# MoE1 as three float32r products, and part of its convolution inside the attention

## The diff under test

x, w_val, w_out and the gated values are split in a high and a low float32r part, and each float32 product becomes three (high by high, low weight by high, high weight by low, or the same for the output). The high products of the first four value tiles come before their low ones. Steps of the convolution and its first tap are issued inside the attention for half of the tiles. qq and kk have one buffer each in place of two, and the loads of a step go ahead of those of v and of the hot rows, except in step 0, where v and the hot rows go first. The carried expert is scanned in twelve tiles side by side and the tiles are joined by a second scan of twelve. The router's logits are summed between the value tiles. Tiles of SBUF are placed anew (not shown).

```diff
@@ -61,6 +61,15 @@
 EVEN_INVERSE_AT = 6
 ODD_SHARE_AT = 2
 EVEN_SHARE_AT = 8
+TAP_AT = 6
+X_HI_ORDER = (0, 2, 4, 6, 1, 3, 5, 7)
+X_HI_AT = {0: (4, 6), 2: (1, 3, 5)}
+X_LO_AT = {2: (2, 4), 4: (6,)}
+GATED_LO_POOL = (14, 15)
+GATED_LO_LAG = 6
+CONV_AT = (8, 10)
+CONV_AT_END = (0, 2)
+CONV_EARLY = 4
 CHOICES_AT = {2: (0, 1, 2), 4: (3, 4)}
 WEIGH_AT = (0, 2)
 ONEHOT_AT = 6
@@ -68,8 +77,8 @@
 LOGITS_TURN_AT = 0
 
 CARRY_AT = 1
-EXPERTS_AT = 4
-RANKS_AT = 5
+EXPERTS_AT = 2
+RANKS_AT = 3
 IDLE_TURNS = 60
 
...
@@ -367,15 +402,14 @@
                 sp.dma_start(qk[r][:, :, :], heads(qkT, n).rearrange("a p s -> p a s")).then_inc(qk_in[r], 16)
 
             def load_twice(n):
-                r = n % 2
-                if n == 2:
+                if n == 1:
                     for a in range(2):
                         sp.wait_ge(first_lo[a], 2)
-                if n > 2:
-                    sp.wait_ge(q_split, 2 * (n - 2))
-                    sp.wait_ge(k_split, 2 * (n - 2))
-                sp.dma_start(qq[r][:, :, :], heads(qqT, n).rearrange("a p s -> p a s")).then_inc(qq_in[r], 16)
-                sp.dma_start(kk[r][:, :, :], heads(kkT, n).rearrange("a p s -> p a s")).then_inc(kk_in[r], 16)
+                if n > 1:
+                    sp.wait_ge(q_split, 2 * (n - 1))
+                    sp.wait_ge(k_split, 2 * (n - 1))
+                sp.dma_start(qq[:, :, :], heads(qqT, n).rearrange("a p s -> p a s")).then_inc(qq_in, 16)
+                sp.dma_start(kk[:, :, :], heads(kkT, n).rearrange("a p s -> p a s")).then_inc(kk_in, 16)
 
             def load_v(n):
                 r = n % 2
@@ -405,15 +439,17 @@
             sp.dma_start(w_outT_sb[:, :, :], w_outT.rearrange("(c p) n -> p c n", p=P)).then_inc(gate_weights_in, 16)
             sp.wait_ge(gate_w_zero, 1)
             sp.dma_start(gate_w[:, :, 0:NE + 1], gates.rearrange("(c p) k -> p c k", p=P)).then_inc(gate_weights_in, 16)
+            load_v(0)
+            sp.dma_start(conv_sb[:, :, :], conv_wT.rearrange("(c p) k -> p c k", p=P)).then_inc(conv_in, 16)
+            place_hot(0)
             load_twice(1)
-            load_v(0)
             for n in range(STEPS):
-                place_hot(n)
                 if n + 2 < STEPS:
                     load_qk(n + 2)
                     load_twice(n + 2)
                 if n + 1 < STEPS:
                     load_v(n + 1)
+                    place_hot(n + 1)
 
             def load_w1(e, r):
 
...
             load_w2(0)
-            load_w1(0, 0)
             sp.wait_ge(blank_ready, 2)
             for n in range(NBLK + 2):
                 sp.dma_start(scattered[n * P:(n + 1) * P, :], blank[:, :]).then_inc(blanked, 16)
-            sp.wait_ge(carryT_copied, 1)
-            for i in range(2):
-                sp.dma_start(carry_line[0:1, i, :], carry_rows[i * TT:(i + 1) * TT, :]).then_inc(line_in, 16)
-            sp.wait_ge(line_ready, 1)
-            sp.dma_start(expert_rows[:, :], expert_line[:, :]).then_inc(rows_of_line, 16)
+            sp.wait_ge(val_ready, 4 * CT)
+            load_w1(0, 0)
 
             sp.wait_ge(y_ready, TT)
             sp.wait_ge(lo_split, PARTS)
...
+            pool.wait_ge(k_split, 2 * (STEPS - 1))
+            pool.wait_ge(w_val_in, 16)
+            pool.tensor_scalar(w_val_hi[:, :, :], w_val_sb[:, :, :], 1.0, 1.0, ALU.mult, ALU.mult).then_inc(w_val_split, 1)
+            pool.wait_ge(w_val_split, 1)
+
+            pool.tensor_tensor(w_val_lo[:, :, :], w_val_sb[:, :, :], w_val_hi[:, :, :].bitcast(F32),
+                               ALU.subtract).then_inc(w_val_split, 1)
             pool.wait_ge(x_ready, 2 * STEPS)
+            pool.wait_ge(w_out_in, 16)
...
+                pool.tensor_tensor(gated_lo[:, c, b, half(g)], gate[:, c, b, half(g)],
+                                   gated_hi[:, c, b, half(g)].bitcast(F32), ALU.subtract).then_inc(gated_lo_pool, 1)
             pool.wait_ge(blank_ready, 3)
             pool.wait_ge(blanked, 16 * (NBLK + 2))
             pool.wait_ge(rows_ready, 1)
...
+            def tap(n):
+
+                c, b = n // B, n % B
+                if n == 0:
+                    act.wait_ge(const_pool, 6)
+                    act.wait_ge(conv_in, 16)
+                act.wait_ge(x_ready, 2 * (n + 1))
+                act.activation(gate[:, c, b, :], xT[:, c, b, 0:S], ACT.Copy,
+                               scale=conv_sb[:, c, 0:1]).then_inc(tap_ready, 1)
+
+            def high_x(n):
+                c, b = n // B, n % B
+                act.wait_ge(s_ready, ALL_UNITS)
+                act.wait_ge(x_ready, 2 * (n + 1))
+                act.activation(x_hi[:, c, b, :], xT[:, c, b, PAD:], ACT.Copy).then_inc(x_hi_ready, 1)
+
             def copy_shares(k):
                 act.wait_ge(shares_ready, k + 1)
...
                         copy_left(w - TURN_LAG)
+                    if w == ALL_UNITS:
+                        high_x(0)
+                        high_x(2)
                     if w < ALL_UNITS:
...
-            act.wait_ge(weights_in, 16 * 3)
-            act.wait_ge(x_ready, 2 * STEPS)
-
-            def tap(c, b):
-
-                act.activation(gate[:, c, b, :], xT[:, c, b, 0:S], ACT.Copy,
-                               scale=conv_sb[:, c, 0:1]).then_inc(tap_ready, 1)
+                if n == STEPS:
+                    for m in X_HI_AT.get(i, ()):
+                        high_x(m)
+                if i == TAP_AT and n > 0:
+                    if n == STEPS:
+                        high_x(STEPS - 1)
+                    tap(n - 1)
 
             def sigmoid_of(n):
                 c, b = n // B, n % B
                 act.wait_ge(conv_ready, n + 1)
                 act.activation(gate[:, c, b, :], gate[:, c, b, :], ACT.Sigmoid).then_inc(gate_ready, 1)
 
-            tap(0, 0)
-            for n in range(CT * B):
-                if n + 1 < CT * B:
-                    tap((n + 1) // B, (n + 1) % B)
+            def high_gated(n):
+
+                c, b, g = n // 4, n // 2 % 2, n % 2
+                act.wait_ge(gated, n + 1)
+                act.wait_ge(conv_ready, 2 * c + b + 1)
+                act.activation(gated_hi[:, c, b, half(g)], gate[:, c, b, half(g)], ACT.Copy).then_inc(gated_hi_ready, 1)
+
+            act.wait_ge(x_lo_ready, 8)
+            for n in range(B):
                 sigmoid_of(n)
+            for n in range(4 * CT):
+                high_gated(n)
+                if n % 2 == 1 and n // 2 + B < CT * B:
+                    sigmoid_of(n // 2 + B)
 
             def split_hi(r, i):
...
+
+                pe.wait_ge(gated, 4 * (m + 1))
+                if m == 0:
+                    pe.wait_ge(out_gates_copied, 1)
+                    pe.wait_ge(x_ready, 2 * STEPS)
+                for q in range(4):
+                    mm = pe.matmul(banks[4][q * BLK:(q + 1) * BLK, 0:HALF], out_gates[:, m, :],
+                                   gate[:, m, q // 2, half(q % 2)], start=(m == 0), stop=(m == CT - 1),
+                                   skip_group_check=True)
+                mm.then_inc(logits_part, 1)
+
+            def value_high(n):
+                m, b, g = n // 4, n // 2 % 2, n % 2
+                if m == 0 and g == 0:
+                    pe.wait_ge(x_hi_ready, 4 * (b + 1))
+                if n >= 4:
+                    pe.wait_ge(gated, n - 3)
+                into = banks[n % 4][:, 0:HALF]
+                for c in range(CT):
+                    pe.matmul(into, w_val_hi[:, c, m * P:(m + 1) * P], x_hi[:, c, b, half(g)],
+                              start=(c == 0), stop=False)
+                    pe.matmul(into, w_val_lo[:, c, m * P:(m + 1) * P], x_hi[:, c, b, half(g)],
+                              start=False, stop=False)
+
+            def value_low(n):
+                m, b, g = n // 4, n // 2 % 2, n % 2
+                if m == 0 and g == 0:
+                    pe.wait_ge(x_lo_ready, 4 * (b + 1))
+                for c in range(CT):
+                    mm = pe.matmul(banks[n % 4][:, 0:HALF], w_val_hi[:, c, m * P:(m + 1) * P], x_lo[:, c, b, half(g)],
+                                   start=False, stop=(c == CT - 1))
+                mm.then_inc(val_ready, 1)
+
+
+            for n in range(4):
+                value_high(n)
+            for n in range(4):
+                value_low(n)
...
 
             def y_tile(t):
                 b, s = t // T, (t % T) * P
+                q = t // 3
                 if t == 0:
-                    pe.wait_ge(gated, 4 * CT)
+                    pe.wait_ge(w_out_split, 1 + CT)
+                if t % 3 == 0:
+                    pe.wait_ge(gated_hi_ready, 4 * CT - 3 + q)
                 if t >= 4:
                     pe.wait_ge(y_copied, t - 3)
                 for c in range(CT):
-                    mm = pe.matmul(banks[t % 4], gate[:, c, b, s:s + P], w_out_sb[:, c, :],
-                                   start=(c == 0), stop=(c == CT - 1))
```

(203 more changed lines are left out.)

91 lines of the change are left out of this document (35 added, 56 removed).

## The program it belongs to

```python
gate_pre = np.zeros((B, S, D))
for k in range(5):
    gate_pre += conv_w[k][None, None, :] * xp[:, k:k + S, :]
gate = 1.0 / (1.0 + np.exp(-gate_pre))
val = x @ w_val                              # (1536, 512) @ (512, 512)
return gate * val @ w_out                    # (1536, 512) @ (512, 512)

logits = np.einsum('bsd,de->bse', x, w_gate)                # MoE2
for s in range(S):
    fresh_e = int(np.argmax(logits[b, s]))
    if s == 0 or local_gate[b, s] < 0.5:
        e = fresh_e
    else:
        e = prev_e if prev_e >= 0 else fresh_e
    prev_e = e
    out[b, s] = p[e] * (np.maximum(x[b, s] @ w1[e], 0.0) @ w2[e])
```

## The kernel as it stood

| | |
|---|---|
| median of three runs | 574.16 us (574.09 to 577.31) |
| the profiled execution, its own time | 576.82 us |
| its span in the trace | 575.1 us |
| TensorE, busy | 546.1 us (95%) |
| VectorE, busy | 353.5 us (61%) |
| ScalarE, busy | 273.5 us (48%) |
| GpSimd, busy | 129.7 us (23%) |
| L1126, step of the convolution, 128x768 | 32 of them, mean 1017 ns |
| L1141, gate product, 128x384 | 16 of them, mean 0.55 us |
| L785, first scores, wait for kA<-hot by DMA | 2.5 us |
| last product of the attention ends | 258.1 us |
| last output tile of MoE1 ends | 346.7 us |
| granted clock of TensorE | 0.99 |

### Profiler output for the unedited kernel

One profiled execution on the slowest core, in us unless ns is written; L12 is line 12 of the kernel. 1 busy time (PEld: TensorE's weight loads), 2 busy tenths in 40 slices (PEclk: granted clock), 3 DMA queues, 4 the chain that ended last, 5 costly groups with the idle time before them and its releaser, 6 DMA issues.

```text
span 575.1 us, 10050 instructions
## 1 busy us (share of the span) xinstructions
PE 546.1 (95%) x3372; PEld 420.9 (73%) x3373; DVE 353.5 (61%) x649; ACT 273.5 (48%) x481; POOL 129.7 (23%) x133
## 2 busy tenths in 40 slices
PE   3789999999999999989999998999999999999994
PEld 1776767677777777745554447999999999999994
DVE  6486868686868687649982510555556547555551
ACT  3466767676767677644324110333334435333330
POOL 1727272727272720000000070010000000000100
PEclk9989999999999999999999998999999999999998
DMA  8905050505050105007930044616383274745641
GB/s 307 344 2 193 27 193 29 193 27 193 29 193 29 29 28 175 2 1 258 309 112 1 2 183 175 210 47 227 129 260 101 78 269 152 217 172 187 223 152 33
DMA packets 34427, 78.96 MB, mean 137 GB/s; under 512 B 4787, under 2 KB 6871, under 8 KB 34392
## 3 DMA queue, kind: packets, MB, share of 16 engines
q1 hardware_dynamic: 29464, 67.29, 35.1%
q0 software_dynamic: 2240, 6.31, 2.9%
q10 hardware_dynamic: 2688, 4.93, 2.7%
HBM read 63.52 MB, written 12.88 MB: 133 GB/s over the span
## 4 chain that ended last, share of the span: by engine, by line
PE 89%; DMA 4%; issue 2%; DVE 2%; ACT 2%; POOL 0%; SPq 0%; ACTq 0%; POOLq 0%; DVEq 0%
PE sq L953 20%; PE pv L814 12%; PE misc L796 11%; PE pv L965 5%; PE pv L966 5%; PE pv L970 5%; PE sq L885 4%; PE sq L872 4%; PE st L872 4%; PE st L885 3%; PE sq L785 3%; PE st L786 3%; PE st L785 3%; PE sq L786 3%; DMA qk<-in_qkT 2%
## 5 line engine op out<-in xcount | busy, mean ns | idle before, releaser
L953 PEld LDWEIGHTS sq<-rowsT,w_sb 128*128 128x128 f32 x1024 | 118.4, 194 | 2.8 <-DVE rowsT L1227 1.5
L953 PE MATMUL sq<-rowsT,w_sb 128*128 128x128 f32 x1024 | 118.6, 277 | 1.3 <-DVE rowsT L1227 1.3
L603 ACT ACTIVATE prob<-prob,row_min 128x768 f32<-128x768 f32 x96 | 89.3, 930 | 13.8 <-DVE prob L1064 13.5
L796 PEld LDWEIGHTS misc<-ident,prob 128*128 128x128 f32 x576 | 66.0, 142 | 29.4 <-ACT prob L603 15.5
L796 PE MATMUL misc<-ident,prob 128*128 128x128 f32 x576 | 81.9, 278 | 2.9 <-DVE probT L1071 1.8
L1071 DVE COPY probT<-misc 128x384 f32<-128x384 f32 x96 | 53.4, 557 | 45.9 <-PE misc L796 45.9
L1153 DVE TENSOR_TENSOR w_lo<-w_in,w_hi 128x1024 fp32r<-128x1024 f32 x64 | 74.4, 1221 | 4.2 <-ACT w_hi L682 3.7
L713 ACT ACTIVATE hidden_hi<-sq 128x512 fp32r<-128x512 f32 x32 | 19.1, 598 | 121.1 <-PE sq L953 121.1
L814 PE MATMUL pv<-probT,v_tok 128*64 128x384 f32 x384 | 72.3, 497 | 4.0 <-ACT lg_tok L582 2.3
L595 ACT ACTIVATE probT<-misc 128x384 f32<-128x384 f32 x96 | 47.0, 489 | 60.1 <-PE misc L796 60.1
L682 ACT ACTIVATE w_hi<-w_in 128x1024 fp32r<-128x1024 f32 x64 | 62.9, 1048 | 16.0 <-DMA w_in<-in_w 9.9
(11 more groups left out here) (176 smaller groups left out, 772.1 us busy)
## 6 DMA issues: line engine op xcount, KB each, us to landing
w_in<-in_w SPq DMA_DIRECT2D x32, 512.0 KB, 4.5
w_sb<-in_w SPq DMA_DIRECT2D x32, 512.0 KB, 3.4
qk<-in_qkT SPq DMA_DIRECT2D x8, 768.0 KB, 4.7
qq<-in_qqT SPq DMA_DIRECT2D x8, 768.0 KB, 6.1
kk<-in_kkT SPq DMA_DIRECT2D x8, 768.0 KB, 7.9
scattered<-blank SPq DMA_DIRECT2D x21, 257.0 KB, 6.9
rows_in<-scattered ACTq DMA_DIRECT2D x18, 257.0 KB, 3.9
v_tok<-in_v SPq DMA_DIRECT2D x16, 192.0 KB, 2.5
```

The source lines that it names most:

```text
L603: act.activation(p[:, :], p[:, :], ACT.Exp, scale=-1.0, bias=row_min[:, u % KEPT_MIN:u % KEPT_MIN + 1], accum_out=sums[k % 2][:, 2 * (j % ...
L796: mm = pe.transpose(misc[:, g, cols(j)], prob[u % KEPT][:, cols(3 * g + j)], ident[:, :])
L953: mm = pe.matmul(banks[f // 4][:, (f % 4) * P:(f % 4 + 1) * P], w1_sb[r][:, c, f * P:(f + 1) * P], rowsT[:, c, :], start=(c == 0), stop=(c ...
```

## A guess before measuring

TensorE was taken to bound every stage the change touches (busy 546.1 of 575.1 us). Gains of 15.2 + 0.8 + 2.5 less 1.5 and 1.5 made 15.5 us, from 574.2 to 558.5 us, between 553 and 566.

## On the chip

Change in run time: -2.4%.

| | before | after |
|---|---|---|
| median, four runs each on one chip | 575.63 us (574.09 to 577.31) | 561.68 us (560.81 to 563.95) |
| ratio | | 0.9762, 95% interval 0.9731 to 0.9793 |
| the profiled execution, its own time / its span | 576.82 / 575.1 us | 560.81 / 559.1 us |
| first scores start | 21.12 us | 18.04 us |
| second step of the attention starts | 49.95 us | 47.85 us |

The kernel is faster, by 13.95 us. The two stages of MoE1, as windows of the kernel after: from the first value product to the first output product, and from there to the end of the output tiles (columns: the window, its length, busy time and instructions of each engine, granted clock, share of DMA, GB/s).

The account below looks back on a forecast made before the run.

Parts of the forecast that it names:

- Products: MoE1's value and output products: three float32r products in place of one float32 product remove 7.7 + 7.5 = 15.2 us.
- Waits in MoE1: MoE1's stages: VectorE, counted at 36 us beside 36 us of TensorE, costs 1.5 us of waits.
- Start: First attention step: hot rows no longer share the DMA engines with the second step's q and k, gaining 2.5 us.
- Attention: Attention: a convolution step or tap in most pairs of units brings VectorE near TensorE's pace, losing 1.5 us.
- First high parts before the last x: Start of MoE1's value products: first high parts run before the last x is ready, saving 0.8 us of waiting.
- Carry by tiles: Output tiles: shorter carry wait and scan keep the scatters hidden behind faster tiles, and give nothing themselves.
- The strongest way to the other side: Attention: 48 pairs each 0.2 us longer (9.6 us), seven steps each waiting 1 us; about 575 us; slower had 0.02.

## Review

### Why the prediction was right

The change made the kernel faster by 13.95 us (575.63 to 561.68 us), and the main cause is the one forecast: MoE1's products in three float32r passes take TensorE less time than in float32. With these products back in float32, their splits left out and all else of the change kept, the kernel took 573.83 us, 12.15 us more. Forecast were 15.5 us less and 558.5 us. The measured time lies 3.2 us above that and inside the range of 553 to 566 us; 1.5 us of the 3.2 us come from the kernel before, whose median had been 574.16 us and is 575.63 us with a fourth execution. The steps did not all hold. Term by term, from the two profiles up to the end of the output tiles (346.50 us before, 333.12 us after, 13.38 us less):

- **Products: forecast 15.2 us, measured 15.3 us in the middle of a run and 13.3 us in the stages.** The middle distances from start to start are 0.323 and 0.429 us for half a float32 product, 0.176 and 0.232 us for a float32r product, which makes 82.5 us before and 67.2 us after: this part was right. The forecast put at nothing what stands between the runs of products. A product that starts after another kind of work, or ends before one, is about 0.1 us longer (271.09 us to the next at 271.38 us), 0.5 us before and 1.5 us after in all; the small groups between the tiles (router, carry, ranks) take 3.9 us before and 4.7 us after; 0.2 us are scattered. This is the term that was mis-sized most.
- **Waits in MoE1: forecast 1.5 us, measured 1.3 us more than before.** 1.2 us of them are one wait for the low part of the gated values, and there VectorE was not simply full: two of its operations were held to the end of GpSimd's own two low parts (1.37 and 0.88 us in place of 0.55 us). Otherwise VectorE keeps up (busy 35.89 of 38.61 us; 36 us had been counted).
- **Start: forecast 2.5 us, measured 3.1 us, of which 2.1 us are left at the second step.** The hot rows landed 2.8 us after their issue in place of 6.0 us. This order of the loads alone took the kernel before from 575.35 to 573.52 us. The missing 1 us goes with GpSimd's split of q and k, which now starts 4.2 us later and meets VectorE's choice of clusters: in all five kernels with the new order an instruction of the split holds the last comparison of the choice until 35.4 to 35.6 us, and the second step starts at 47.85 to 47.93 us, whatever the clock was. That this is the cause is read from the timelines, not tried by itself.
- **Attention: forecast 1.5 us lost, spread over the pairs by the convolution. This step failed in its mechanism.** The convolution and its taps cost nothing that can be seen, and they stand in two of six pairs of a step and not in most: 40 of 41 pairs stay within 0.03 us or shorten by up to 0.18 us, in all 0.8 us by the last step. The loss is 2.4 us in a single pair, by one GpSimd instruction (the low part of w_val, 4.56 us) that blocked a VectorE operation of 0.16 us for 3.57 us. With that instruction in eight pieces and the convolution as it was, the pair took 4.64 us in place of 7.02 us. That 2.4 us lost and 0.8 us won come to 1.6 us, near the forecast, is luck.
- **First high parts before the last x: forecast 0.8 us, measured 0.85 us.** The lead grows from 0.56 us at the scores after the long pair to 1.41 us at the first value product, and the wait of 0.75 us for the last x is gone.
- **Carry by tiles: forecast no gain of its own, but needed to keep the scatters hidden. Right.** With the slots known 8.3 us later, about as late as before, the kernel took 567.14 us, 5.5 us more.

Together: -13.3 + 1.3 - 1.4 = -13.4 us, where the -1.4 us is the earlier start of the first value product.

**Behind the output tiles the forecast had nothing, and there the change gives another 1.2 us.** From the first expert product on, the profiled run of the kernel before needed 2.8 us more. In 1.6 us of that the change has no part that can be seen: the first 64 products took 9.04 us before and 7.41 us after, at a granted clock of 0.87 and 1.00 in the first 13 us, and with w_val split in eight pieces they took 9.03 us again. The other 1.2 us lie behind them, at full clock in both: from the next group of products (364.91 us before, 350.13 us after) TensorE is done in 202.9 us before and 201.7 us after. The 202.9 us return in the kernel before with only its loads moved, and the 201.7 us in all four kernels with the rest of the change, the one with float32 products in MoE1 too. So this gain is the change's, but not its products'. It lies in the float32r products of 512 columns of the experts: 24 of them take 5.70 us in the first block before and 5.54 us after. The change places the tiles in SBUF anew, which may be the cause; no run moved them alone, so the cause stays open. The change's own part of the 16.0 us between the two spans is then about 13.2 us at the first expert product and 1.2 us after it, 14.4 us, near the 13.95 us of the medians.

The strongest way to the other side was that all 48 pairs lengthen by 0.2 us and that q and k, now with one buffer each, hold up every step by 1 us. Neither happened: no pair waits for the loads.

The Trainium skill, page "SBUF — State Buffer", section "Who interferes with whom", says of the port pair that VectorE and GpSimd share that whoever issues first gets it for the whole instruction when VectorE is in a two-port mode, and the other fully blocks; it counts tensor_scalar among the operations that can enter such a mode. The trace agrees: VectorE's operation on the sums ended 0.03 us after GpSimd's in the whole form and took 0.51 us beside pieces. The Trainium skill says in the same section that a VectorE instruction with two inputs in SBUF contends with a GpSimd instruction that reads SBUF. The trace agrees: the comparisons and the low parts ended 0.4 us after GpSimd's instruction. It says there that tensor_reduce never contends on this chip, and the reduce of the cluster choice kept its 0.54 us beside GpSimd at 25.69 us. The Trainium skill, page "FP8 and Floating Point Precision", section "TensorE Precision Notes", counts four passes for true FP32; 0.645 us against 0.175 us for a product of 384 columns (3.7 times) is near it.

### What to carry to other kernels

Where TensorE is full, three float32r products in place of one float32 product pay (0.53 against 0.65 us at 384 columns), if the splitting engines keep up and what hid behind the longer products still hides behind the shorter ones: here late slots would have given back 5.5 of 14 us. Before moving work onto an engine that looks full, look at which instructions of other engines block it; VectorE near its limit took the moved convolution at no cost that could be seen, and one long instruction on GpSimd cost 2.4 us. Cut such an instruction in pieces: in eight pieces it cost nothing that could be seen. And compare the stages that a change does not touch as well: here they hid 1.2 us of gain.

### What the runs showed that was not expected

- A VectorE operation on 128x6 elements took 3.57 us beside one GpSimd tensor_tensor of 128x2048, and 0.51 us beside eight of 128x256. It goes the other way too: GpSimd's high part of w_out (128x2048) took 5.14 us while VectorE computed low parts of x, and the same operation on w_val took 1.90 us in the attention.
- A pause of TensorE of 4.4 us ahead of the experts lowered its granted clock to 0.76 over the next 13 us, at a cost of 2.9 us in 64 products. With pauses of 0.7 us and 1.3 us the clock was 1.00 in one profiled run and 0.87 in another (9.03 us for the same products, in the kernel with the pieces); the kernels do not differ there, and what decides between the two was not found.
